# Two coupled layers and a recurrence on one core: the first two units written out, unit 1 with tiles of its own

**Trace summary.** The page is one execution under the profiler, slowest core; times in us unless marked ns, Lnnn a source line. Parts: engine busy times, 40 slices in busy tenths (PEclk is TensorE's granted clock), DMA queues, the critical chain, the costliest instruction groups (busy, mean ns, idle before and its releaser), DMA issues.

```text
span 1151.3 us, 36471 instructions
## 1 busy us (share of the span) xinstructions
PE 1068.9 (93%) x16102; PEld 913.3 (79%) x16102; DVE 588.7 (51%) x1306; ACT 397.3 (35%) x782; POOL 107.2 (9%) x99
## 2 busy tenths in 40 slices
PE   2477889999999999999999999999999999999998
PEld 1477778888888877777888787888888888888887
DVE  6697957667675765656756123443223232323222
ACT  2232433434444533443342335542223222222222
POOL 6022020202021110101000000000000000000000
PEclk9989879999999999999999999999999999999999
DMA  5648263345436352635243123330100102020000
GB/s 180 207 128 217 60 176 81 115 104 153 122 94 173 91 138 57 166 79 143 43 125 80 42 91 119 106 88 1 60 1 5 55 1 60 1 60 1 23 1 23
DMA packets 134987, 99.82 MB, mean 87 GB/s; under 512 B 96560, under 2 KB 111920, under 8 KB 134832
## 3 DMA queue, kind: packets, MB, share of 16 engines
q1 hardware_dynamic: 132384, 85.06, 27.7%
q0 software_dynamic: 2448, 12.45, 3.1%
HBM read 78.61 MB, written 18.87 MB: 85 GB/s over the span
## 4 chain that ended last, share of the span: by engine, by line
PE 80%; issue 8%; DVE 6%; DMA 2%; POOL 2%; ACT 1%; SPq 1%; ACTq 0%; DVEq 0%; POOLq 0%
PE bank L736 16%; PE bank L787 11%; PE pair L787 11%; PE bank L751 4%; PE bank L807 4%; PE bank L805 4%; PE bank L806 4%; PE bank L752 4%; PE bank L753 4%; DVE prod L1173 2%; DVE t_unit L1177 2%; PE bank L712 2%; PE bank L755 2%; PE bank L756 2%; PE bank L559 2%
## 5 line engine op out<-in xcount | busy, mean ns | idle before, releaser
L1222 DVE TENSOR_TENSOR g_lo<-g_full,g_hi 128x512 fp32r<-128x512 f32 x168 | 120.9, 720 | 243.5 <-ACT g_hi L992 243.4
L992 ACT CAST g_hi<-g_full 128x512 fp32r<-128x512 f32 x168 | 104.4, 621 | 134.7 <-DVE g_full L1274 131.6
L736 PE MATMUL bank<-x_hi,w_up 128*128 128x512 f32 x480 | 136.2, 414 | 2.1 <-issue 2.1
L985 ACT ACTIVATE g_full<-bank 128x512 f32<-128x512 f32 x96 | 57.5, 598 | 215.6 <-PE bank L736 208.7
L1173 DVE TENSOR_TENSOR prod<-t_unit,p_unit 128x126 f32<-128x126 f32 (+22 forms) x372 | 103.6, 278 | 37.3 <-DMA p_unit<-p_dram 26.1
L1177 DVE TENSOR_TENSOR t_unit<-t_unit,prod 128x126 f32<-128x126 f32 (+22 forms) x372 | 105.3, 283 | 12.8
L736 PEld LDWEIGHTS bank<-x_hi,w_up 128*128 128x128 f32 x480 | 86.0, 190 | 21.5 <-issue 2.5
L736 PE MATMUL bank<-x_lo,w_up 128*128 128x512 f32 x288 | 83.7, 400 | 0.0
L1274 DVE TENSOR_TENSOR g_full<-pair,h_sb 128x512 f32<-128x512 f32 x36 | 24.9, 691 | 112.8 <-PE pair L787 112.0
L751 PE MATMUL bank<-g_hi,w_dn 128*128 128x512 f32 x192 | 77.4, 403 | 2.0 <-DVE g_lo L1222 1.8
L752 PE MATMUL bank<-g_hi,w_dn 128*128 128x512 f32 x192 | 75.6, 394 | 0.0
(11 more groups left out here) (143 smaller groups left out, 2357.4 us busy)
## 6 DMA issues: line engine op xcount, KB each, us to landing
b_sb<-in_bF SPq DMA_DIRECT2D x12, 512.0 KB, 6.0
a_sb<-in_aF SPq DMA_DIRECT2D x24, 256.0 KB, 6.4
k_sb<-in_kF SPq DMA_DIRECT2D x12, 512.0 KB, 4.8
p_unit<-p_dram SPq DMA_DIRECT2D x24, 256.0 KB, 4.2
v_sb<-in_vF SPq DMA_DIRECT2D x12, 512.0 KB, 6.7
r_sb<-in_rF SPq DMA_DIRECT2D x12, 512.0 KB, 8.1
w_raw<-in_wF SPq DMA_DIRECT2D x20, 260.0 KB, 3.4
stage<-in_w_out POOLq DMA_DIRECT2D x7, 640.0 KB, 4.5
```

The source lines that it names most:

```text
L736: last = nc.tensor.matmul(up_bank(m)[:], lhs, rhs, start=(e == 0), stop=(e == len(products) - 1))
L992: nc.scalar.copy(g_hi[:, m % 2], g_full[:]).then_inc(g_hi_ready, 1)
L1222: nc.vector.tensor_tensor(g_lo[:, m % 2], g_full[:], g_hi[:, m % 2].bitcast(F32), ALU.subtract).then_inc(g_lo_ready, 1)
```

**Starting point.**

- time, median of 3: 1145.78 us (1142.57 to 1151.41)
- the profiled execution's own time: 1153.02 us
- its span: 1151.3 us
- TensorE busy: 1068.9 us (93%)
- VectorE busy: 588.7 us (51%)
- ScalarE busy: 397.3 us (35%)
- GpSimd busy: 107.2 us (9%)
- granted TensorE clock, mean: 0.977

**Computes.**

```
for t in range(S):                      # B, H, S, D = 4, 8, 768, 40
    y[:, :, t] = einsum('bhd,bhde->bhe', rt, state)
    Sa = einsum('bhde,bhe->bhd', state, at)
    state = state * wt[:, :, None, :] - einsum('bhd,bhe->bhde', Sa, bt)
    state = state + einsum('bhd,bhe->bhde', vt, kt)
x = y.transpose(0, 2, 1, 3).reshape(3072, 320)
h = x @ w_in                            # 320 x 2048
x = maximum(0.01 * h, h) @ w_out        # 2048 x 320
gate = 1 / (1 + exp(-(x @ w_gate)))     # 320 x 1536
out = (gate * (x @ w_val)) @ w_out2     # 1536 x 320
```

**Change tried.** Windows -2 to 1, which were part of the loop over g, become straight lists for each engine (`tensor_start`, `scalar_start`, `vector_start` and the head of `sync_program`); the loop begins at window 2. In these lists:

- Unit 1 has its own k, p, t (inverse), t (loaded) and v_nu tiles, in room that two down weights of the first MLP take later. The p loads have two semaphores.
- Products of the start go to banks 1, 2, 3 besides 4 to 7.
- VectorE scales a and b of chunks 0 to 7 and k of chunks 0 to 5; GpSimd only scales what comes later.
- Loads of k and b stand ahead of load_x and of the window where they are used; load_x(0) follows store_y(3).
- The first-chunk products `sn` and `y_begin` (with a state of zero) are left out for chunks 0 and 2.
- MLP steps 0 to 3 run in front of unit 2; windows 2 and 3 hold 5 steps each behind them, so that window 4 starts with step 14, as before.
- The fills of the old table are replaced with fills in the new lists, 40 of them in front of the first step.

```diff
+        spares = ExitStack()
+        spare_a = sb(spares, "spare_a", [P, GT * DN])
+        spare_b = sb(spares, "spare_b", [P, GT * DN])
+        spares.close()
+        w_dn3 = sb(ctx, "w_dn3", [P, GT, DN], F32R)
+        w_dn2 = sb(ctx, "w_dn2", [P, GT, DN], F32R)
         w_up = [sb(ctx, f"w_up{i}", [P, 5, GW], F32R) for i in range(4)]
-        w_dn = [sb(ctx, f"w_dn{i}", [P, GT, DN], F32R) for i in range(4)]
+        w_dn = [sb(ctx, f"w_dn{i}", [P, GT, DN], F32R) for i in range(2)] + [w_dn2, w_dn3]
...
+        START = 2
+
+        def k_of(u):
+            if u == 1:
+                return spare_a[:, 0:2 * BLK].rearrange("p (c q t) -> p c q t", c=2, t=L)
+            return k_sb[:]
...
+        def t_of(u):
+            if u == 1:
+                return spare_b[:, 0:2 * BLK].rearrange("p (c q t) -> p c q t", c=2, t=L)
+            return t_sb[:]
...
-        p_loaded = sem("p_loaded")
+        p_loaded = [sem(f"p_loaded{i}") for i in range(2)]
...
+        START_ORDER = [("a", 0), ("a", 1), ("a", 2), ("a", 3), ("ka", 0), ("ka", 1), ("kb", 0), ("kb", 1),
+                       ("rhs", 0), ("ka", 2), ("first", 0), ("ut", 0), ("u", 0), ("a", 4),
+                       ("st", 0), ("vrur", 0), ("rhs", 1), ("y", 0), ("first", 1), ("ka", 3), ("ut", 1), ("u", 1), ("sn", 1),
+                       ("st", 1), ("vrur", 1), ("kb", 2), ("rhs", 2), ("y", 1), ("kb", 3), ("a", 5),
+                       ("first", 2), ("ut", 2), ("u", 2), ("st", 2), ("vrur", 2), ("rhs", 3), ("y", 2), ("first", 3),
+                       ("ut", 3), ("u", 3), ("sn", 3), ("st", 3), ("vrur", 3), ("a", 6), ("y", 3), ("ka", 4),
+                       ("ka", 5), ("kb", 4), ("kb", 5), ("a", 7)]
...
+        STEPS = {(2, 0): [0, 1, 2, 3], (2, 1): [], (2, 2): [4], (2, 3): [5], (2, 4): [], (2, 5): [6], (2, 6): [7],
+                 (2, 7): [8], (3, 0): [], (3, 1): [], (3, 2): [9], (3, 3): [10], (3, 4): [], (3, 5): [11],
+                 (3, 6): [12], (3, 7): [13]}
+        LATE_COLUMNS = {(2, 2): (3, 0, 7), (2, 3): (3, 7, 13), (2, 4): (3, 13, 20), (2, 5): (3, 20, 27),
...
+            pool.wait_ge(inv_ready, 4)
+            pool.wait_ge(p_loaded[1], 32)
+            for i in range(8):
+                load_piece(pool, i)
+            for g in range(START, NU):
...
-                wait(sp, column_ready, (C - 1) * u)
+                if u > 1:
+                    sp.wait_ge(column_ready, (C - 1) * (u if u > 2 else 1))
                 for z in range(2):
-                    sp.dma_start(p_unit[z * MX:(z + 1) * MX].rearrange("p s t -> p (s t)"),
-                                 p_dram.rearrange("m s t -> m (s t)")).then_inc(p_loaded, 16)
+                    sp.dma_start(p_unit_of(u)[z * MX:(z + 1) * MX].rearrange("p s t -> p (s t)"),
+                                 p_dram.rearrange("m s t -> m (s t)")).then_inc(p_loaded[u % 2], 16)
...
         def sync_program(sp):
             load_w(sp, 0)
+            load_b(sp, 0)
             load_w(sp, 1)
-            load_b(sp, 0)
             load_a(sp, 0)
             load_a(sp, 1)
-            load_k(sp, 0)
             load_w(sp, 2)
-            load_w(sp, 3)
             load_b(sp, 1)
             load_a(sp, 2)
+            load_k(sp, 0)
+            load_w(sp, 3)
             load_a(sp, 3)
             store_p(sp, 0)
             store_p(sp, 1)
             load_p(sp, 0)
+            load_w(sp, 4)
             load_v_tok(sp, 0)
-            load_w(sp, 4)
-            load_late(sp, 0)
+            load_k(sp, 1)
             store_p(sp, 2)
             store_p(sp, 3)
+            load_p(sp, 1)
+            load_v_r(sp, 0)
+            load_v_nu(sp, 0)
+            load_v_nu(sp, 1)
+            load_a(sp, 4)
+            load_b(sp, 2)
+            load_k(sp, 2)
             store_t(sp, 0)
             load_t(sp, 0)
-            load_p(sp, 1)
-            load_a(sp, 4)
+            load_a(sp, 5)
             load_w(sp, 5)
-            for g in range(NU):
+            store_p(sp, 4)
+            load_v_tok(sp, 1)
+            store_t(sp, 1)
+            store_y(sp, 0)
+            load_t(sp, 1)
+            load_a(sp, 6)
+            load_w(sp, 6)
+            store_p(sp, 5)
+            load_p(sp, 2)
+            store_y(sp, 1)
+            load_v_r(sp, 1)
+            load_v_nu(sp, 2)
+            load_b(sp, 3)
+            load_a(sp, 7)
+            load_v_tok(sp, 2)
+            store_y(sp, 2)
+            load_w(sp, 7)
+            store_p(sp, 6)
+            store_y(sp, 3)
+            load_x(sp, 0)
+            load_k(sp, 3)
+            load_b(sp, 4)
+            load_v_r(sp, 2)
+            load_w(sp, 8)
+            load_a(sp, 8)
+            store_t(sp, 2)
+            load_t(sp, 2)
+            store_p(sp, 7)
+            load_p(sp, 3)
+            load_w(sp, 9)
...
-        FILL = {("kb", -1): 14,
-                ("first", 0): 2, ("cross", 0): 14, ("ut", 0): 4, ("vrur", 0): 6,
-                ("first", 1): 2, ("cross", 1): 2, ("ut", 1): 2, ("st", 1): 2, ("vrur", 1): 10, ("kb", 0): 4,
-                ("first", 2): 2, ("cross", 2): 14, ("ut", 2): 4, ("vrur", 2): 4,
-                ("first", 3): 2, ("cross", 3): 2, ("ut", 3): 2, ("st", 3): 1, ("vrur", 3): 6, ("kb", 1): 6,
-                ("first", 4): 2, ("cross", 4): 24}
-
-        def fill(pe, place, n):
-
-            for _ in range(FILL.get((place, n), 0)):
+        def fill(pe, count):
+
+            for _ in range(count):
                 nc.tensor.matmul(bank[0][:, 0:P], ident[:], ident[:], start=True, stop=True)
+
+        def tensor_start(pe):
+            fill(pe, 16)
+            for n in range(4):
+                pe_a_ka(pe, n, None)
+            pe_a_ka(pe, None, 0)
+            pe_a_ka(pe, None, 1)
+            pe_kb(pe, 0)
+            pe_kb(pe, 1)
+            pe_rhs_begin(pe, 0)
+            pe_rhs_end(pe, 0)
+            pe_a_ka(pe, None, 2)
+            fill(pe, 12)
+            pe_first(pe, 0)
+            fill(pe, 2)
+            pe_cross(pe, 0)
+            fill(pe, 2)
+            pe_ut_u(pe, 0)
+            pe_a_ka(pe, 4, None)
+            fill(pe, 2)
+            pe_st(pe, 0)
+            pe_vrur(pe, 0)
+            fill(pe, 4)
+            pe_rhs_begin(pe, 1)
+            pe_rhs_end(pe, 1)
+            pe_y_end(pe, 0)
+            pe_first(pe, 1)
+            fill(pe, 2)
+            pe_cross(pe, 1)
+            pe_a_ka(pe, None, 3)
+            pe_ut_u(pe, 1)
+            pe_sn(pe, 1)
+            fill(pe, 2)
+            pe_st(pe, 1)
+            pe_vrur(pe, 1)
+            pe_kb(pe, 2)
+            pe_rhs_begin(pe, 2)
+            pe_rhs_end(pe, 2)
+            pe_y_begin(pe, 1)
+            pe_y_end(pe, 1)
...
+            pe_y_end(pe, 3)
+            pe_a_ka(pe, None, 4)
+            pe_a_ka(pe, None, 5)
+            pe_kb(pe, 4)
+            pe_kb(pe, 5)
+            fill(pe, 40)
...
+                        if (g, s, m) == (START, 0, 2):
+                            pe_a_ka(pe, 7, None)
...
+        def dve_b(dve, n):
+            u, c = divmod(n, 2)
+            dve.wait_ge(b_loaded[u % 2], 16 * (u // 2 + 1))
+            dve.wait_ge(inv_ready, n + 1)
+            t = b_sb[:, u % 2, c]
+            nc.vector.tensor_tensor(t, t, inverse_decay(n), ALU.mult).then_inc(b_scaled, 1)
+
+        def dve_a(dve, n):
+            u, c = divmod(n, 2)
+            dve.wait_ge(a_loaded[n % 4], 16 * (u // 2 + 1))
+            dve.wait_ge(decay_ready, n + 1)
+            t = a_sb[:, n % 5]
+            nc.vector.tensor_tensor(t, t, decay[:, n % 6, :, 0:L], ALU.mult).then_inc(a_scaled, 1)
+
+        def dve_k(dve, n):
+            u, c = divmod(n, 2)
+            dve.wait_ge(k_loaded, 16 * (u + 1))
+            dve.wait_ge(inv_ready, n + 1)
+            t = k_of(u)[:, c]
+            nc.vector.tensor_tensor(t, t, inverse_decay(n), ALU.mult).then_inc(k_scaled, 1)
+
+        def dve_unit_scaled(dve, n):
+            dve_decay(dve, n)
+            dve_b(dve, n)
+            dve_a(dve, n)
...
+        def vector_start(dve):
+            for n in range(3):
+                dve_unit_scaled(dve, n)
+            dve_k(dve, 0)
+            dve_unit_scaled(dve, 3)
+            dve_k(dve, 1)
+            inverse_first(dve, 0)
+            inverse_columns(dve, 0, 0, 12)
+            dve_ka(dve, 0)
+            dve_ka(dve, 1)
+            inverse_columns(dve, 0, 12, C - 1)
+            inverse_first(dve, 1)
+            inverse_columns(dve, 1, 0, 8)
+            dve_k(dve, 2)
+            dve_k(dve, 3)
+            dve_unit_scaled(dve, 4)
+            inverse_columns(dve, 1, 8, 15)
+            dve_ka(dve, 2)
+            inverse_columns(dve, 1, 15, 23)
+            dve_st(dve, 0)
+            dve_vrur(dve, 0)
+            inverse_columns(dve, 1, 23, C - 1)
+            dve_y(dve, 0)
+            dve_unit_scaled(dve, 5)
+            dve_st(dve, 1)
+            dve_vrur(dve, 1)
+            dve_ka(dve, 3)
+            split_lo(dve, 0)
+            split_lo(dve, 1)
+            dve_y(dve, 1)
+            split_lo(dve, 2)
```

(139 more changed lines are left out.)

260 lines of the change are left out of this document (144 added, 116 removed).

**Forecast.** The change was taken to be worth whatever earlier window 4 starts, bound before by a serial chain, not TensorE work. 48 - 14 - 15 + 5 = 24 us gave 1122 us, between 1110 and 1137.

**Outcome.** Run time went up by 1.8%.

The changed kernel takes 1165.66 us (median of 4 runs, 1164.44 to 1172.13) against 1145.76 us in the same comparison. The ratio is 1.018, interval 1.0125 to 1.0235: 20 us slower, where 24 us faster was forecast. The profiled execution of the kernel before took 1153.0 us, 7 us above its median, so the two spans differ by less (12 us) than the times.

What follows compares the result with a forecast made beforehand.

Steps and rivals of the forecast that it cites:

- Unit 1's columns at once, done at 71, 20 us earlier.: Start: unit 1's inverse columns, with own p and t tiles, start at about 44 us and end at 71, 20 us earlier.
- From there to y of chunk 3 37 us, y at 108.: Start: from the end of unit 1's columns to y of chunk 3 takes 37 us, 52 before, so y at 108.
- 12 us from that y to the first product.: Start: storing y of chunk 3 and loading x, then first MLP product after 12 us instead of 24: 120 instead of 168.
- Part is given back: 14 + 15 - 5 = 24 us.: Up to window 4: 14 us and 15 us given back, less 5 us for chunk work done ahead.
- the head of unit 2: Unit 2's first quarter, about 14 us, already done before the first MLP product in the old kernel, now behind it.
- four uncovered places: Windows 2 and 3: fewer steps cover the chain rhs, first, cross, ut; four places of 3 to 5 us, 15 in all.
- VectorE falls behind, y of chunk 3 only at 135, 1150 us: Strongest slower case: VectorE's fixed order delays y3 to 135, uncovered windows at a lower clock give back the rest: 1150 us.
- about 10 us more, mostly beside that: VectorE gets about 10 us more scaling, mostly beside the uncovered places in windows 2 and 3.
- the way from unit 1's inverse to x: Start: the serial chain from unit 1's columns through y of chunk 3 and x to the first MLP product, 48 us earlier.

**Why the prediction was wrong.**

Main cause of the measured outcome: the change made unit 1's inverse 21 us earlier (its t stored at 70.2 us, 91.7 before) but those of units 2 and 3 later, 156.1 us against 136.9 and 213.3 against 189.4, and it is these that windows 2 and 3 wait for. Chunk 5's a product, the last that unit 2's p needs, stood behind chunk 1's chain and kb of chunks 2 and 3, so VectorE stood 10.65 us for p and started at 103.6 us, hardly sooner than before (105.0). From there to the store of t it took 53 us (32 before). 47.7 of it lie between the first column and the end of the last: the columns themselves took 18.4 us (20.9 before), VectorE's other work between them 21.6 (11.0 before) and its idle time 7.7 (none before). The fixed list has state, vrur and y of chunks 2 and 3, scaling, four splits, ka, x and g there. The last 4.8 us the finished t stood in SyncE's queue, behind a load of w that waits for chunk 7's decays on VectorE. Unit 3's p load stands behind unit 2's t and chunk 7 (166.9 us, 144.8 before), and so it went on: late t, late clearing of t on ScalarE (11.7 us), TensorE's waits of 5.4 and 4.5 us, and the granted clock at 0.51 from 220 to 240 us.

That the order sets most of this is shown by a kernel with the same VectorE work and the same steps in front, but p of unit 2 early, its columns nearly in one go, its t stored at once, unit 3's inverse early and 28 fills fewer: t at 118 and 184 us, 1152.9 us, 12.7 of the 20 us back (ratio to the kernel before 1.0049 instead of 1.018, clear of each other's intervals). With the steps at their old places, moving unit 3's inverse forward alone gave 16.7 us (1178.9 to 1162.3); with the steps in front, where chunk 7's work had to move forward with it, it gave 4 us, within the noise.

Step by step:

- "Unit 1's columns at once, done at 71, 20 us earlier." Right: t stored at 70.2 us.
- "From there to y of chunk 3 37 us, y at 108." Wrong by 21 us: it took 59 (70.2 to 128.9), more than the 52 of before, where the forecast counted VectorE's work and one t round trip. Not counted were TensorE's wait of 7.1 us for r, loaded behind the p store and load in SyncE's queue, VectorE's 10.65 us for p, and TensorE's products at the slow level: the granted clock is 0.78 from 50 to 100 us (0.86 before). With both waits taken away, y of chunk 3 followed y of chunk 1 after 33.0 us instead of 40.0, but the time fell by only 2.6 us, within the intervals. The two waits are part of the missing 21 us; that they cost the kernel time is not shown.
- "12 us from that y to the first product." 16.6 (128.9 to 145.5). The 40 fills in front of it end only at 145.0 us, and x's low part is ready at 145.4, its work on VectorE standing behind nine of unit 2's columns. So the first product was 22 us earlier and not 48.
- "Part is given back: 14 + 15 - 5 = 24 us." Measured 40: y of chunk 7 comes 17.6 us later than before (268.87 against 251.23) although the first product came 22.2 us earlier. The forecast took the head of unit 2 and four uncovered places and put the inverses of units 2 and 3 at nothing. From the first product to y of chunk 7 it took 123 us (83.5 before), and 108 with unit 3's inverse early; 4.5 of these 15 us had moved in front of the first product, so that inverse alone is some 11 us of it.
- "VectorE falls behind, y of chunk 3 only at 135, 1150 us" was named as the way to the other side. It was the right engine but for the wrong product: y of chunk 3 came at 129, and the columns of units 2 and 3 were what fell behind. The time, 1165.7, was worse than this case too.
- The four steps in front were suspected in the course of the study. Put back, they gave 1162.3 us against 1161.6 with unit 3's inverse early, and 1178.9 against 1165.7 with it late, so in the change they fill a wait. But with unit 2's columns moved up as well, the kernel with the steps in front took 1168.5 us and the one with the old places 1157.9: in another order they may cost.
- The scaling on VectorE ("about 10 us more, mostly beside that"): it was 15 us (22 instructions of 0.68 to 0.69 us). With a and b of chunks 4 to 7 and k of chunks 2 to 5 put back on GpSimd the ratio was 1.0167 against 1.0148, within the noise. That this scaling cost nothing fits, but the stretch of unit 2's columns shows that VectorE's list as a whole was not free.

The failed step of the sum is that it followed one unit. The start was priced as the way from unit 1's inverse to x (48 us gained, 22 measured), and only 24 us were taken off up to window 4, with nothing for the inverses of units 2 and 3, which came 19 and 24 us later; 40 us were lost there. The Trainium skill ("Perfetto Trace Analysis", Per-engine timelines) calls VectorE, ScalarE and GpSimd strict FIFOs; the trace agrees, ScalarE's 11.7 us wait for t holding kb with it. What was worth pricing is each queue's order, behind each wait and between the columns.

Open: about 6 us (1152.9 against 1146.7, ratio 1.0049) are still lost in the kernel with unit 2's p early and both inverses moved up, and the forecast's gain with them. From the first product to y of chunk 7 it takes 109 us there, with a 3.1 us wait for GpSimd and a granted clock of 0.76 between 200 and 250 us (1.00 before). Which of this is the uncovered places and which the clock was not separated. Nor is it shown that the 6 us lie there: in its profiled execution (1149.6 us) y of chunk 8 comes at 282.75 us, 2.4 us before that of the kernel before. The kernel was also a bundle, and its parts, the 28 fills among them, are not priced one by one.

**What to carry to other kernels.**

When a start-up chain is shortened, follow the next units too: write down when each unit's slowest product (here the inverse) ends before and after, not only that of the unit that was moved. In a static list on an in-order engine, work that sets the pace must stand in front of work that can wait or that waits for another engine, and the loads and stores it needs must be issued before others that wait; moving it alone is not enough if what is pushed behind it feeds the same chain. A large step forward at one landmark (22 us here) says nothing until the same landmark some windows later has been read.

**What the runs showed of the hardware.**

- Idle products (fills) in the start hold TensorE's clock up: the same 32 products took 0.81 us with them and 1.29 us without. The kernel took 1175.8 us without them and 1165.7 with, 10 us by the medians and about 6 by the ratios to the kernel before (1.0229 and 1.018), whose intervals overlap.
- A granted clock of 1.00 in a row does not mean full speed when TensorE was idle before. In the kernel without fills the first product group ran where the record says 1.00 (8 to 20 us) and took 1.98 us:

```profile
10.63 1.98 PE L661 MATMUL bank<-a_sb,b_sb 40*64 40x64 f32 x32 [10.63 <-DVE a_sb L1382]
```

  In the changed kernel, right behind 16 fills, the same 32 instructions took 1.15 us:

```profile
12.18 1.15 PE L661 MATMUL bank<-a_sb,b_sb 40*64 40x64 f32 x32
```

  and the same products of chunk 2, at 19.1 us, took 1.97 us, where its granted clock was 0.50. So 1.97 us is the 1.2 GHz level, whatever the record says at the start. In the kernel without fills it says 1.00 up to 100 us, while its products run at the slow level.
- The start varies by itself. In eight profiles, one each of kernels that are the same up to there, y of chunk 0 came between 70.1 and 77.6 us. A difference of some us at one landmark in a single profile can't be read as an effect.
